# Dense stages of a recurrent block: one plain fp32 product in place of three products of high and low parts

### What is the reference?

```python
# 1. attention, B=4, H=8, S=768, D=48: a delta-rule recurrence over t
y[:, :, t] = einsum('bhd,bhde->bhe', q[:, :, t], state)
v_old = einsum('bhde,bhd->bhe', state, kt)
state = state + bt * einsum('bhd,bhe->bhde', kt, vt - v_old)
# 2. spatial gating, x: (4, 768, 384), d_ff = 1024
h = gelu_tanh(x @ w_in)
u, v = h[..., :512], h[..., 512:]
v_n = layer_norm(v) * g_ln
v_s = einsum('ts,bsd->btd', w_sg, v_n) + b_sg
x = x + (u * v_s) @ w_out
# 3. channel mix, FC = 1024
xk = mu_k * x + (1 - mu_k) * x_prev
xr = mu_r * x + (1 - mu_r) * x_prev
v = relu(xk @ w_k) ** 2 @ w_v
out = sigmoid(xr @ w_r) * v
```

### Which lines change?

Every dense product becomes one `matmul` call on plain fp32 operands, in the same order. The splits, their tiles and their semaphores go; weights are loaded straight to where they are used; the square of the channel mix is one VectorE instruction, and its mixed inputs are written in place. TensorE's loop over batches in the spatial stage is written out.

```diff
-def split_product(mm, out, pairs, first=True, last=True):
-    for i, ((sh, sl), (mh, ml)) in enumerate(pairs):
-        mm(out, sh, mh, start=first and i == 0, stop=False)
-        mm(out, sh, ml, start=False, stop=False)
-        ins = mm(out, sl, mh, start=False, stop=last and i == len(pairs) - 1)
+def product(mm, out, pairs, first=True, last=True):
+    for i, (stationary, moving) in enumerate(pairs):
+        ins = mm(out, stationary, moving, start=first and i == 0, stop=last and i == len(pairs) - 1)
     return ins
...
             def hidden(b, i):
-                pe.wait_ge(x_hi, b * n.CH + (i + 1))
-                pe.wait_ge(x_lo, b * n.CH + (i + 1))
+                if b == 0 and i == 0:
+                    pe.wait_ge(keep["w_in_in"], 16 * n.KT)
...
-                    split_product(mm, banks.of("h", 2 * i + half)[:], [
-                        ((x_tile[0][:, i % 2, k, :], x_tile[1][:, i % 2, k, :]), (w_in[0][:, k, cols], w_in[1][:, k, cols]))
-                        for k in range(n.KT)]).then_inc(h_done, 1)
+                    product(mm, banks.of("h", 2 * i + half)[:], [
+                        (xT[:, k, at:at + P], w_in[:, k, cols]) for k in range(n.KT)]).then_inc(h_done, 1)
...
             hidden(0, 0)
-            with pe.Fori(0, n.B - 1) as b:
+            for b in range(n.B):
                 batch(b)
-            batch(n.B - 1)
...
             def value(t, f):
-                pe.wait_ge(k2_lo, t * n.KF + (f + 1))
+                pe.wait_ge(k2_ok, t * n.KF + (f + 1))
...
-                    last = split_product(mm, v_bank[d][:, 0:TC], [
-                        ((w_v[0][:, f, cols], w_v[1][:, f, cols]), (k2[0][:, f % RING, :], k2[1][:, f % RING, :]))],
-                        first=f == 0, last=f == n.KF - 1)
+                    last = product(mm, v_bank[d][:, 0:TC], [(w_v[:, f, cols], k2[:, f % RING, :])],
+                                   first=f == 0, last=f == n.KF - 1)
...
             def square(t, f):
...
-                nc.vector.tensor_tensor(sq[:, f % 2, :], kr[:, f % 2, :], kr[:, f % 2, :], ALU.mult).then_inc(sq_ok, 1)
-
-            def square_lo(t, f):
-
-                dve.wait_ge(k2_hi, t * n.KF + (f + 1))
-                nc.vector.tensor_tensor(k2[1][:, f % RING, :], sq[:, f % 2, :], k2[0][:, f % RING, :].bitcast(fp32),
-                                        ALU.subtract).then_inc(k2_lo, 1)
+
+                dve.wait_ge(v_step, t * n.KF + (f + 1))
+                nc.vector.tensor_tensor(k2[:, f % RING, :], kr[:, f % 2, :], kr[:, f % 2, :], ALU.mult).then_inc(k2_ok, 1)
```

More of the change, by code:

```diff
@@ L521, in right_side @@
                                         ALU.subtract).then_inc(rhs_ready[lane], 1)
[L523 to L532, removed]
             def low_part(q, lane):
@@ L576, in step @@
                         update(i, lane)
-                if not prepare:
-                    weights_low(0)
                 if parts:
@@ L589, in step @@
                         read_scores(i, 0)
-                        if not prepare:
-                            weights_low(1)
                     if advance and lv == L0 + 2:
                         read_scores(i, 1)
[L594 to L597, removed]
                     if parts and lv == L0 + 1:
@@ L735, in _ @@
                 step(i)
-            act.wait_ge(keep["w_in_in"], 16 * n.KT)
-            act.wait_ge(turned[0], NV * NS)
-            act.wait_ge(turned[1], NV * NS)
             read_first(NS - 1, 0)
             read_first(NS - 1, 1)
[L742 to L745, removed]
             for lane in LANES:
@@ L979, in spatial @@
 def spatial(nc, n, dram, keep, bank):
-    fp32, fp32r = mybir.dt.float32, mybir.dt.float32r
+    fp32 = mybir.dt.float32
     ALU, ACT = mybir.AluOpType, mybir.ActivationFunctionType
@@ L995, in sb @@
             return ctx.enter_context(nc.sbuf_tensor(name, shape, dt))
-        def parts(name, shape):
-            return sb(name + "_hi", shape, fp32r), sb(name + "_lo", shape, fp32r)
-        sb("place_of_x_tile", [P, 4, n.KT, P])
+        sb("place_of_w_r", [P, n.KT, n.DM])
+        sb("place_of_xk0", [P, n.KT, TC])
+        xk0 = keep["xk0"]
         vg = sb("vg", [P, VR, n.FH])
-        x_tile = keep["x_tile"]
-        w_in, w_sg, w_out = keep["w_in"], parts("w_sg", [P, n.CH, n.S]), parts("w_out", [P, n.FT, n.DM])
+        w_in, w_sg, w_out = keep["w_in"], keep["w_sg"], sb("w_out", [P, n.FT, n.DM])
         u = sb("u", [P, n.CH, n.FH])
-        z = parts("z", [P, n.CH, n.FH])
+        z = sb("z", [P, n.CH, n.FH])
         gated = sb("gated", [P, 2, n.FH])
-        gT = parts("gT", [P, n.FT, n.TB])
+        gT = sb("gT", [P, n.FT, n.TB])
         stats, mv = sb("stats", [P, 2, 6]), sb("mv", [P, 2, 2])
@@ L1010, in spatial @@
         neg_half, spacer = sb("neg_half", [P, 1]), sb("spacer", [P, 1])
-        w_hi, w_lo = sem("w_hi"), sem("w_lo")
-        out_in, out_hi, out_lo = sem("out_in"), sem("out_hi"), sem("out_lo")
-        x_hi, x_lo, half_ok = keep["x_hi"], keep["x_lo"], sem("half_ok")
+        out_in, half_ok = sem("out_in"), sem("half_ok")
         h_done, h_read, s_done, s_read = sem("h_done"), sem("h_read"), sem("s_done"), sem("s_read")
-        t_done, t_hi, t_read, o_done, o_read = sem("t_done"), sem("t_hi"), sem("t_read"), sem("o_done"), sem("o_read")
+        t_done, t_read, o_done, o_read = sem("t_done"), sem("t_read"), sem("o_done"), sem("o_read")
         stats_ok, agg_ok, eps_ok, rstd_ok = sem("stats_ok"), sem("agg_ok"), sem("eps_ok"), sem("rstd_ok")
-        centred, z_hi, z_lo = sem("centred"), sem("z_hi"), sem("z_lo")
-        k_hi, k_diff, k_mixed, xk_hi = sem("k_hi"), sem("k_diff"), sem("k_mixed"), sem("xk_hi")
+        centred, z_ok, k_diff = sem("centred"), sem("z_ok"), sem("k_diff")
         order, ahead = [("h", i) for i in range(2, 2 * n.CH)], [("h", 0), ("h", 1)]
@@ L1044, in hidden @@
             def hidden(b, i):
-                pe.wait_ge(x_hi, b * n.CH + (i + 1))
-                pe.wait_ge(x_lo, b * n.CH + (i + 1))
+                if b == 0 and i == 0:
+                    pe.wait_ge(keep["w_in_in"], 16 * n.KT)
+                if b == 1 and i == 0:
+                    pe.wait_ge(keep["y_stored"], keep["n_stores"])
+                at = b * (n.S + 1) + 1 + i * P
                 for half in range(2):
-                    if i > 0 or not isinstance(b, int):
+                    if i > 0 or b > 0:
                         banks.wait_free(pe, b if i > 0 else b - 1, "h", 2 * i + half)
                     cols = slice(half * n.FH, (half + 1) * n.FH)
-                    split_product(mm, banks.of("h", 2 * i + half)[:], [
-                        ((x_tile[0][:, i % 2, k, :], x_tile[1][:, i % 2, k, :]), (w_in[0][:, k, cols], w_in[1][:, k, cols]))
-                        for k in range(n.KT)]).then_inc(h_done, 1)
+                    product(mm, banks.of("h", 2 * i + half)[:], [
+                        (xT[:, k, at:at + P], w_in[:, k, cols]) for k in range(n.KT)]).then_inc(h_done, 1)
             def mix(b, i, tiles, last):
@@ L1063, in mix @@
                     if i == 0:
[L1064 to L1069, removed]
+                        pe.wait_ge(z_ok, b * n.CH + (c + 1))
+                        if b == 0 and c == 0:
+                            pe.wait_ge(keep["weights_in"], 16 * (keep["n_weights"] - 1))
+                    ins = product(mm, banks.of("s", i)[:], [(w_sg[:, c, rows], z[:, c, :])],
+                                  first=c == 0, last=c == n.CH - 1)
                 if last:
@@ L1087, in project @@
                     banks.wait_read(pe, b, "t", (half + 1) * HT - 1)
-                    pe.wait_ge(out_lo, 1)
+                    if b == 0 and half == 0:
+                        pe.wait_ge(out_in, 16)
                 banks.wait_free(pe, b, "o", i)
                 cols = slice(d * P, (d + 1) * P)
-                split_product(mm, banks.of("o", i)[:, 0:n.TB], [
-                    ((w_out[0][:, f, cols], w_out[1][:, f, cols]), (gT[0][:, f, :], gT[1][:, f, :]))
-                    for f in range(n.FT)]).then_inc(o_done, 1)
+                product(mm, banks.of("o", i)[:, 0:n.TB], [
+                    (w_out[:, f, cols], gT[:, f, :]) for f in range(n.FT)]).then_inc(o_done, 1)
             def batch(b):
                 for kind, i in order:
-                    if (kind, i) == ahead[0] and not isinstance(b, int):
+                    if (kind, i) == ahead[0] and b < n.B - 1:
                         hidden(b + 1, 0)
@@ L1131, in normalised @@
                 act.wait_ge(rstd_ok, b * n.CH + (i + 1))
[L1132 to L1143, removed]
+                nc.scalar.activation(z[:, i, :], vg[:, i % VR, :], ACT.Copy, scale=rstd[:, i % 2:i % 2 + 1]).then_inc(z_ok, 1)
             def batch(b):
@@ L1153, in batch @@
                     if i >= VR:
-                        act.wait_ge(z_lo, b * n.CH + (i - VR + 1))
+                        act.wait_ge(z_ok, b * n.CH + (i - VR + 1))
```

(186 more changed lines are left out.)

24 lines of the change are left out of this document (1 added, 23 removed).

### Where does the old version spend its time?

One profiled execution on the slowest core, in us unless ns is written; L12 is line 12 of the kernel. 1 busy time (PEld: TensorE's weight loads), 2 busy tenths in 40 slices (PEclk: granted clock), 3 DMA queues, 4 the chain that ended last, 5 costly groups with the idle time before them and its releaser, 6 DMA issues. The chain is left out here.

```text
span 880.4 us, 18876 instructions
## 1 busy us (share of the span) xinstructions
PE 811.0 (92%) x7618; PEld 702.8 (80%) x7618; DVE 547.5 (62%) x1023; ACT 392.6 (45%) x804; POOL 263.7 (30%) x408
## 2 busy tenths in 40 slices
PE   1589999999999999699999999999999999999997
PEld 1488888888888888578888888887878888888886
DVE  8868887788887767574363363367286737455432
ACT  6646765567655575452242242143053424243331
POOL 6866678667797541040020020020000000000000
PEclk9979999999999999799999999999999999999999
DMA  6413442334431353140000000000000000000000
GB/s 152 118 40 69 99 104 81 69 68 102 102 79 39 85 136 122 46 170 1 1 0 0 0 0 0 0 1 1 1 1 16 21 36 1 36 1 36 1 36 36
DMA packets 24446, 41.99 MB, mean 48 GB/s; under 512 B 9904, under 2 KB 14640, under 8 KB 23216
## 3 DMA queue, kind: packets, MB, share of 16 engines
q1 hardware_dynamic: 24368, 40.90, 17.4%
HBM read 34.30 MB, written 4.72 MB: 44 GB/s over the span
## 5 line engine op out<-in xcount | busy, mean ns | idle before, releaser
L668 ACT ACTIVATE joined<-bank 128x512 f16<-128x512 f32 x96 | 53.0, 592 | 104.3 <-PE bank L784 104.3
L1195 POOL TENSOR_TENSOR rstd<-vareps,neg_half 128x1 f32<-128x1 f32 x24 | 23.7, 987 | 191.8 <-DVE vareps L1217 191.8
L1468 ACT ACTIVATE kr<-bank 128x512 f32<-128x512 f32 x48 | 28.6, 595 | 94.9 <-PE bank L940 94.9
L1539 DVE TENSOR_TENSOR sq<-kr 128x512 f32<-128x512 f32 x48 | 33.2, 691 | 53.8 <-ACT kr L1468 53.8
L476 DVE TENSOR_TENSOR joined<-bank,level_mask 128x512 f16<-128x512 f32 x96 | 62.7, 685 | 6.1 <-PE bank L772 5.3
L673 ACT ACTIVATE inv_t<-bank 128x512 f16<-128x512 f32 x120 | 65.5, 609 | 0.0
L938 PE MATMUL bank<-w_in_hi,x_tile_hi 128*128 128x512 f32 x144 | 57.3, 398 | 7.1 <-PEq L46 6.0
L346 POOL TENSOR_TENSOR ib<-neg_b,id 128x512 f16<-128x512 f32 x46 | 57.5, 1278 | 17.8 <-DVE neg_b L467 15.2
L772 PE MATMUL bank<-joined,ib 128*128 128x64 f16 x960 | 47.6, 195 | 15.4 <-POOL ib L346 9.5
L658 ACT ACTIVATE coef_upper<-upper,token 128x128 f32<-128x128 f32 x192 | 61.1, 405 | 0.0
L1178 ACT ACTIVATE gT_hi<-bank 128x512 fp32r<-128x512 f32 x24 | 14.0, 597 | 103.3 <-PE bank L1079 103.3
(11 more groups left out here) (175 smaller groups left out, 2201.8 us busy)
## 6 DMA issues: line engine op xcount, KB each, us to landing
kq<-in_kq SPq DMA_DIRECT2D x24, 384.0 KB, 6.1
k_row<-in_k_row SPq DMA_DIRECT2D x12, 512.0 KB, 3.6
raw<-in_k_block SPq DMA_DIRECT2D x12, 384.0 KB, 4.3
v_row<-in_v_row SPq DMA_DIRECT2D x12, 384.0 KB, 3.5
out_dram<-o_sb SPq DMA_DIRECT2D x6, 768.0 KB, 3.3
raw<-in_w_sg SPq DMA_DIRECT2D x1, 2304.0 KB, 8.7
raw<-in_w_in SPq DMA_DIRECT2D x3, 512.0 KB, 5.8
raw<-in_w_k SPq DMA_DIRECT2D x1, 1536.0 KB, 6.7
```

Source lines behind the costliest of these rows:

```text
L668: nc.scalar.activation(blocks(inv[q % 2][:, lane], lv, 0), packed(bank_a[lane], lv), ACT.Copy).then_inc(inv_ready[lane], 1)
L1468: nc.scalar.activation(kr[:, f % 2, :], banks.of("k", n.KF * t + f)[:, 0:TC], ACT.Relu).then_inc(k_read, 1)
L1539: nc.vector.tensor_tensor(sq[:, f % 2, :], kr[:, f % 2, :], kr[:, f % 2, :], ALU.mult).then_inc(sq_ok, 1)
```

### How long did it take before?

| | before |
| --- | --- |
| median of three runs | 880.05 us |
| profiled execution, its own time | 882.18 us |
| span of that execution | 880.4 us |
| TensorE matmul busy | 811.0 us (92%), 7618 records |
| TensorE weight load busy | 702.8 us (80%) |
| VectorE busy | 547.5 us (62%) |
| ScalarE busy | 392.6 us (45%) |
| GpSimd busy | 263.7 us (30%) |
| granted TensorE clock, mean | 0.986 |

### What was expected?

The prediction took TensorE to bound the kernel from 371 to about 878 us, with the splits off the path. Its terms: 880 + 134 (120 and 14 for products of 512 and 384 columns) - 7 = 1007 us, range 985 to 1032.

### What happened to the run time?

Slower: a run takes 13.1% more time than it did.

The changed kernel takes 995.48 us (median of four runs, 993.14 to 996.08) against 880.08 us: a ratio of 1.131, 95% interval 1.1289 to 1.1331, so 13% slower, 115.4 us.

A forecast was written before the change was run, and what follows sets the result against it.

The forecast's parts named there:

- What bounds the dense stages: From 371 us to about 878 us: TensorE sets the time, busy all 40.00 us from 680 to 720 us.
- the splitting is off the path: Dense stages: VectorE and ScalarE, which split, are busy 22 and 14 of 40 us, so removing splits does not set the end.
- The cost of a plain product: Dense stages: two records at two cycles per column, 0.88 us for 512 columns and 0.67 us for 384; +120 and +14 us.
- 14 ns on each plain record: Dense products: time taken per plain record on top of two cycles per column at 2.4 GHz.
- Its other reading: Plain product of 512 columns: 0.81 us if 17 ns of a record are fixed, as two split-record widths suggested.
- the split product at 0.69 us: Dense stages before the change: three records make a product of 512 columns cost about 0.69 us, of 384 columns 0.52 us.
- 7 us come back from waits and idle time: Short waits for split parts and part of the idle stretch between attention and dense stage: together perhaps 7 us saved.
- The rival of 715 us: Dense stages: weight loads hold 128-column records, so 512-column ones cost 0.23 us, a product 0.46 us; about 715 us; faster 0.08.

### Why was the prediction right?

The prediction was 1007 us, in a range of 985 to 1032 us; the kernel takes 995.48 us.

**Main cause.** A plain fp32 product of 512 columns occupies TensorE for 0.858 us (two records, 0.429 us apart), the three float32r products that it replaces for about 0.68 us (0.227 us apart). The 630 such products cost 630 x 0.177 = 112 us more, the 96 of 384 columns 96 x 0.125 = 12 us, together 124 us. With the changed kernel's structure kept and every product taken from the same two small tiles, plain fp32 took 995.05 us and three float32r products 872.97 us: a difference of 122.1 us that nothing but the kind of product makes. In cycles at the granted clock of 1.00 (2.4 GHz) the plain product takes 0.858 x 2400 / 512 = 4.02 per column. The Trainium skill says under FP8 and Floating Point Precision, in TensorE Precision Notes, that true fp32 makes four passes through the array; this trace agrees with its 4.02, though no row shows the passes themselves.

**What bounds the dense stages: right.** The prediction held that TensorE sets the time there and that the splitting is off the path. TensorE is busy 40.00 of 40 us in a stretch of the channel mix before and after. VectorE and ScalarE lost 181 us of work, and with the new structure and three float32r products of tiles that need no splitting the kernel was only 6.9 us under the one before (interval 4 to 9 us). The splitting, with the waits that it made, had cost about that much, if the new structure by itself costs nothing; the rest was hidden under the matmuls.

**The cost of a plain product: the number right, the way to it in part luck.** The prediction read two records for one product, which is so, and took two cycles per column from the attention stage's records of 128 columns, 0.114 us apart. At 384 and 512 columns the two cycles hold: 0.322 and 0.429 us. But the records of 128 columns could not show them. In the same stage before the change, plain fp32 records of 96 columns stand as far apart as those of 128 (start us, length us of the group):

```profile
304.80 0.83 PE L832 MATMUL bank<-kq,state 128*128 128x128 f32 x6
307.72 0.94 PE L842 MATMUL bank<-upd,k_row 128*128 128x96 f32 x7
```

One of these records lasts 0.275 us, so (0.83 - 0.275) / 5 and (0.94 - 0.275) / 6 both give 0.111 us; at two cycles per column 96 columns would take 0.080 us. Something other than the moving columns holds both widths. Each record comes with a weight load of 128 columns, and the loads start equally far apart, so they are the likely cause; no run took them away. That two cycles for 128 columns, 0.107 us, lie just under this floor is luck: read at 96 columns in the same way, the price would have been 2.8 cycles per column.

**The mis-sized terms, which partly cancelled.** The prediction put 14 ns on each plain record beside its columns, a figure carried over from the float32r records, which stand 13 ns above their 213 ns. A plain record has 2 ns on top of its 427 ns at 512 columns and 2 ns on top of 320 ns at 384. With 1452 records, 12 ns too much is 17 us too much. The 0.114 us that it read at 128 columns already left no more than 7 ns over two cycles per column. (Its other reading, 0.81 us with 17 ns fixed, rested on a slip: the two widths, 1.36 us for six records and 0.52 us for three, give 13 ns, and with that 0.83 us.) The other way, it priced the split product at 0.69 us, which is three records at its mean of 0.230 us over a stretch of 40 us; in a row the records stand 0.227 us apart, 0.68 us a product, and 630 times 0.01 us is 6 us too little.

It also let 7 us come back from waits and idle time, and about 10 us did. At the rates above, the dense products fill 478 of the 504.8 us of the dense stretch before and 602 of the 621.1 us after, so what is not products shrank from about 26 to 19 us, by nearly 8 us. The waits that the profile names make 2.4 us of that. By the distances between starts in the two traces, some 280 split records stood more than 5 ns beyond their usual distance, about 3 us in all, and no plain one did. And in the trace before, after a pause of 1.4 us for the low part of `gT`, the clock fell to its lower level, 1.2 GHz, for a stretch in which records of 384 columns stood 0.320 us apart, which cost 1.5 us:

```profile
630.80:634.20 3.40, 3.40 (x13) 3.40 (x12) 0.00 (x0) 0.00 (x0) 0.00 (x0) 0.50 0.02 5
```

The other 2.5 us are the attention stage's, as below. With these corrections 1007 - 17 + 6 - 3 gives 993 us; the time was 995.48 us, the traced span 994.2 us. The idle stretch ahead of the first dense matmul, part of which was to come back, hardly moved, 6.0 to 5.8 us, with nothing left to split. In the trace after, SyncE issues the last six transfers of the attention stage's output from 363.5 to 367.3 us, and TensorE and VectorE go on from 368 us; that these transfers hold the two was not tried.

**The rival of 715 us: its condition seen, its price refuted.** It held that records of 128 columns are held by their weight loads and not by their columns, and that a plain record of 512 columns therefore costs no more than a float32r one, 0.23 us. The first half is what the rows of 96 columns bear out, and with the dense products cut into matmuls of 128 columns the records again stood 0.112 us apart, with weight loads busy 40 of 40 us (1018.88 us, one run). The second half failed: a plain record of 512 columns costs 0.429 us. Two float32r records per product do take 714.36 us, so the price was right for that type.

**What stays open.** Where the 13 ns of a float32r record come from. And why the attention stage ended 2.5 us sooner: it was not tried, but the granted clock points to run-to-run differences and not to the change. Early in that stage (35 to 60 us; first before, then after) it was:

```profile
35.00:60.00 25.00, 21.03 (x295) 19.30 (x294) 15.03 (x35) 14.57 (x37) 13.14 (x26) 0.80 0.20 63
35.00:60.00 25.00, 21.90 (x326) 20.53 (x323) 15.97 (x37) 13.42 (x35) 14.31 (x28) 0.86 0.18 58
```

It fell to 1.2 GHz there after 4 us in which TensorE was busy for 2.6 us before the change and 2.0 us after it. In the traces of four test kernels, with nearly the same attention stage, a clock of 0.86 in this stretch went with a first dense matmul at 367.4 and 368.1 us, and 0.93 with 366.7 and 366.9 us; here it was 371.06 us at 0.80 and 368.58 us at 0.86.

### What carries over to other kernels?

Fewer instructions is not less work on TensorE: count the cycles per column. Here plain fp32 took four cycles per column and three float32r products a little over three, so the split was the cheaper way wherever VectorE and ScalarE had room to hide it. Before scaling a rate from narrow matmuls to wide ones, look at a second width: records of 96 and of 128 columns cost the same here, so neither shows a price per column, while 384 and 512 do. And before removing work from an engine, look whether the engine that bounds the stage gets anything back; 181 us off two engines with slack were worth about 7 us.

### What was not expected of the hardware?

- The fixed cost of a record differs by type. At a granted clock of 1.00 float32r records have 13 ns over their columns at 512 and at 384 columns, and plain fp32 records 2 ns. In the first microseconds of the dense stage before, after 6.0 us of idle time and with the clock at its lower level, float32r records stood (374.18 - 371.62) / 6 = 0.427 us apart, exactly 512 columns at 1.2 GHz: the 13 ns are not there at all. The Trainium skill gives a fixed cost of about 2.5 ns per matmul at full clock (TensorE: Matmul & The Clock Gate, section "Wait — 56ns, not 53.3ns?"). The plain records of 512 and 384 columns agree with it, the float32r records do not.

```profile
371.62 0.63 PE L939 MATMUL bank<-w_in_lo,x_tile_hi 128*128 128x512 f32 x1
...
374.18 0.63 PE L939 MATMUL bank<-w_in_lo,x_tile_hi 128*128 128x512 f32 x1
...
371.50:374.70 3.20, 3.20 (x9) 2.43 (x9) 3.20 (x5) 3.20 (x5) 0.00 (x0) 0.50 0.71 248
```

- Plain fp32 records of 96 and 128 columns, each with a stationary operand of 128 x 128, start 0.111 to 0.112 us apart whatever their width, in the attention stage and in the dense products cut into 128 columns.
- Weight loads overlap one another: with the products cut into 128 columns a load lasts 192 ns in the records, yet loads start 0.112 us apart. The length of a load is not its rate.
